# Preparing the gates of an LSTM-like attention one chunk first, the rest on GpSimd and ScalarE

## Chip, cores and metric

The kernel runs on one core of a Trainium2 chip. The metric is the time of one execution in device microseconds (us), lower is better; a time of the kernel is the median of several executions.

## What is computed

Three layers run one after the other. The first is a gated linear attention (mLSTM) over batch 4, 8 heads, 768 tokens, head size 40; its output (3072 tokens of 320 values) goes through a routed mixture of 8 experts, and that through a "soft" mixture with 32 slots. The change touches only the first layer's start.

```python
for t in range(S):                      # attention, S = 768
    m_new = np.maximum(f_gate[:, :, t] + m, i_gate[:, :, t])
    f_stab = np.exp(f_gate[:, :, t] + m - m_new)
    i_stab = np.exp(i_gate[:, :, t] - m_new)
    m = m_new
    C = f_stab[:, :, None, None] * C + i_stab[:, :, None, None] * np.einsum('bhd,bhe->bhde', vt, kt)
    n = f_stab[:, :, None] * n + i_stab[:, :, None] * kt
    h_tilde = np.einsum('bhde,bhe->bhd', C, qt)
    denom = np.maximum(np.abs(np.einsum('bhd,bhd->bh', n, qt)[:, :, None]), 1.0)
    y[:, :, t] = 1.0 / (1.0 + np.exp(-o_gate[:, :, t])) * h_tilde / denom
# then x = y by token; moe: top-1 of 8 experts (320 -> 1024 -> 320); moe2: soft mixture, 32 slots
```

## The kernel before

**Tiling.** The attention is done in chunks: C = 6 chunks of P = 128 tokens, for each of B = 4 batches, so NT = 24 steps. Step i is chunk i // 4 and batch i % 4, all eight heads at once. `gates` is one tile in SBUF of which the rows 0 to 31 (one for each batch and head) hold the f gate (`gf`), the i gate (`gi`) and what is made of them (`gg`, `gG`, `gr`, `gm`), 768 columns each.

**Gate preparation.** VectorE (lines 833 to 847) waits for both gates from memory, runs a scan of 768 columns (`gm`, the running maximum), makes the log decay `gg`, runs a second scan that starts anew at each chunk (`gG`), and makes the source term `gi` and the term to the chunk's end `gr`. Each of these eight instructions waits for the one before. Then it makes `head_of` and `batch_of` (masks from the identity matrix `ident`, that GpSimd writes first), and splits `gG` and `gi` into a rounded high part and a low part for TensorE: ScalarE writes the high parts (lines 711, 712), VectorE the low ones (853, 856) and a copy (855). From the split gates of one chunk VectorE (for later chunks GpSimd, `expand_gates`) fills `exp_rows` and `exp_cols`, the two operands of the product that gives the log decays between all pairs of tokens of a chunk. GpSimd fills the constant halves of both (lines 474, 476). ScalarE also exponentiates `gr` and `gf` (713, 714); TensorE turns these into columns (`gate_columns`, lines 1236 to 1247), and VectorE copies them out (869, 870) and signals `g_ready`.

**One step of the loop.** Each engine runs its own list of instructions, and semaphores tie them. For step i: TensorE `exponents(i)` (L1165, two products of 512 columns), ScalarE `decays` (L657), GpSimd `mask_decays` (L522), TensorE `scores(i)` (L1177), VectorE `weigh(i)` (L884: scores times decays), TensorE `outputs(i)` (L1194; from chunk 1 on also L1188), VectorE `numerators` (L897 to 901) and `denominators` (L909), GpSimd `gate_times_den` (L530, 531), VectorE `gate_reciprocal` (L875), GpSimd `finish_x` (L515), TensorE `x_transpose` (L1211). The state: GpSimd `state_values` (L499, needs `g_ready`), TensorE `new_state` (L1205), VectorE `next_state` (L919, 921), ScalarE `state_blocks` (L677). On TensorE the turn i of the loop holds exponents(i+1), scores(i), outputs(i-1), new_state(i-1), x_transpose(i-3) in this order; the gate columns come in turn 0 behind scores(0). On VectorE and GpSimd the code ahead of the loop ends with the wait for `g_ready`: VectorE's first `weigh` and GpSimd's `value_ones(0)` (L491) come behind it.

SyncE issues all loads of q, k, v and o (three buffers, step i+3 waits for the end of step i) and, between them, the expert weights. The matmuls of `scores` and `outputs` are fp32; each stands in the trace as two instructions.

Of the kernel before, what the change touches and what calls it, by code (L numbers as in the profile page):

```python
# [20 lines left out]
ALU = mybir.AluOpType  # L21
# [8 lines left out]
P = 128  # L30
# [16 lines left out]
def build(nc, i_gate, f_gate, qk_rows, kvo_rows, w_gate, phi, w1_main, w1_rest, w2, v1_main, v1_rest, v2, out):  # L47
# [24 lines left out]
    with ExitStack() as ctx:  # L72
# [60 lines left out]
        tdecay = gates[:, 3 * S:3 * S + 2 * C * BH].rearrange("p (a c h) -> p a c h", a=2, c=C)  # L133
        sdecay = gates[:, 3 * S + 384:3 * S + 480].rearrange("p (n c) -> p n c", c=C)
        end_decay = gates[0:BH, 3 * S + 480:3 * S + 672].rearrange("p (a n c) -> p a n c", a=2, c=C)
# [75 lines left out]
        lgT = sin_[:, 0:P]  # L211

# [81 lines left out]
        g_high, masks_ready, exp_const, exp_first, exp_next = sem("g_high"), sem("masks_ready"), sem("exp_const"), sem("exp_first"), sem("exp_next")  # L294
# [17 lines left out]
        blocks_clear = sem("blocks_clear")  # L312
# [31 lines left out]
        STATES = NT - B  # L344

# [112 lines left out]
        def _(pool):  # L458
# [12 lines left out]

            pool.wait_ge(masks_ready, 1)
            for n in range(2):
                g.tensor_copy(exp_rows[n][HD:P], head_of[HD:P, :].unsqueeze(2).broadcast_to([HD, H, P])).then_inc(exp_const, 1)
                pool.wait_ge(exp_const, 2 * n + 1)
                g.tensor_copy(exp_cols[n][0:HD], batch_of[0:HD, :].unsqueeze(2).broadcast_to([HD, B, P])).then_inc(exp_const, 1)
                pool.wait_ge(exp_const, 2 * n + 2)
            for n in range(B):
                g.memset(blocks[n], 0.0).then_inc(blocks_clear, 1)
# [38 lines left out]
            def mask_decays(i):  # L518

                pool.wait_ge(dec_raw, i + 1)  # L520
                d = dec[i % 2]
                g.affine_select(out=d, in_=d, compare_op=ALU.is_ge, fill=0.0, base=0,  # L522
                                pattern=[[0, 2], [0, NP], [1, P]], channel_multiplier=-1).then_inc(dec_ready, 1)

# [8 lines left out]
            def expand_gates(c):  # L533
# [3 lines left out]
                pool.wait_ge(w_ready, B * (c - 1) + 1)  # L537
                ch.step(g.tensor_tensor(exp_rows[c % 2][0:HD], split_gates[0:HD, c * P:(c + 1) * P].unsqueeze(1).broadcast_to([HD, H, P]),
# [15 lines left out]
            mask_decays(0)  # L554
            pool.wait_ge(g_ready, 1)
            for i in range(NT + 2):
                c, b = ORDER[min(i, NT - 1)]
                if i < NT:
                    value_ones(i)
# [6 lines left out]
                if i + 1 < NT:  # L566
                    mask_decays(i + 1)
# [81 lines left out]
        def _(act):  # L649
# [19 lines left out]
            def state_blocks(i):  # L669

                c, b = ORDER[i]
                if i == 0:
                    act.wait_ge(blocks_clear, B)
# [36 lines left out]
            act.wait_ge(g_scan, 1)  # L710
            s.activation(split_gates_r[0:BH, :], gG[:, :], ACT.Copy).then_inc(g_high, 1)
            s.activation(source_high[0:BH, :], gi[:, :], ACT.Copy).then_inc(g_high, 1)
            s.activation(gr[:, :], gr[:, :], ACT.Exp).then_inc(g_exp, 1)
            s.activation(gf[:, :], gG[:, :], ACT.Exp).then_inc(g_exp, 1)
            decays(0)
            for i in range(NT + 3):
                if i + 1 < NT:
                    decays(i + 1)
# [111 lines left out]
        def _(dve):  # L830
# [3 lines left out]
            ch.step(v_.memset(gr[:, :], 1.0))  # L834
            ch.step(v_.memset(gr[:, :].rearrange("p (c t) -> p c t", c=C)[:, :, 0:1], 0.0))
            dve.wait_ge(gates_in, 32)

            ch.step(v_.tensor_tensor_scan(gm[:, 1:S + 1], gf[:, :], gi[:, :], NEG, ALU.add, ALU.max))
            ch.step(v_.tensor_tensor(gg[:, :], gf[:, :], gm[:, 0:S], ALU.add))
            ch.step(v_.tensor_tensor(gg[:, :], gg[:, :], gm[:, 1:S + 1], ALU.subtract))  # L840
            ch.step(v_.memset(gg[:, 0:1], 0.0))
            ch.step(v_.tensor_tensor_scan(gG[:, :], gr[:, :], gg[:, :], 0.0, ALU.mult, ALU.add))
            ch.step(v_.tensor_tensor(gi[:, :], gi[:, :], gm[:, 1:S + 1], ALU.subtract))
            ch.step(v_.tensor_tensor(gi[:, :], gi[:, :], gG[:, :], ALU.subtract))
            G_end = gG[:, :].rearrange("p (c t) -> p c t", c=C)[:, :, P - 1:P]
            v_.tensor_tensor(gr[:, :].rearrange("p (c t) -> p c t", c=C), gi[:, :].rearrange("p (c t) -> p c t", c=C),
                             G_end.broadcast_to([BH, C, P]), ALU.add).then_inc(g_scan, 1)
# [4 lines left out]
            dve.wait_ge(g_high, 1)  # L852
            v_.tensor_tensor(split_gates[BH:2 * BH, :], gG[:, :], split_gates[0:BH, :], ALU.subtract)
            dve.wait_ge(g_high, 2)
            v_.tensor_copy(split_gates[2 * BH:3 * BH, :], source_high[0:BH, :].bitcast(F32))
            ch.step(v_.tensor_tensor(split_gates[3 * BH:4 * BH, :], gi[:, :], source_high[0:BH, :].bitcast(F32), ALU.subtract))
# [8 lines left out]
            for a in range(2):  # L865
                v_.tensor_tensor(end_decay[:, a, :, :], eG_end.broadcast_to([BH, BH // 2, C]),
                                 pair[:, a, :].unsqueeze(2).broadcast_to([BH, BH // 2, C]), ALU.mult).then_inc(g_parts, 1)
# [714 lines left out]
```

## Time and profile before

| what | us |
|---|---|
| median of 3 executions | 586.22 |
| lowest and highest | 584.45, 593.98 |
| the profiled execution, its own time | 585.13 |
| span of its profile | 583.3 |

So 1.8 us of the profiled execution lie outside the span. Engines busy over the span: TensorE 87% (507.0 us), GpSimd 56%, VectorE 56%, ScalarE 33%. The attention takes the span up to about 178 us, the routing up to about 210 us, the rest is the two mixtures. A row of the timeline has the start in us from the span's start, the duration in us, the engine and line, the operation and its tiles with partitions x columns, the count of instructions merged, and in brackets how long the engine sat idle before and what ended it. PEclk in a table of stretches is the clock that the records say TensorE was granted, 1.00 being 2.4 GHz and 0.50 being 1.2 GHz.

### The profile page before, as it was taken

Reading aid. Unit: us, or ns where it says so; the run is one execution under the profiler, and the core shown is the slowest. Engines: PE = TensorE matmul, PEld = TensorE weight load, DVE = VectorE, ACT = ScalarE, POOL = GpSimd, SP = SyncE. Lnnn points to the kernel's source line nnn. Section 1 sums busy time; section 2 is a strip of 40 time slices with the busy share of each in tenths; the row PEclk is TensorE's granted clock in tenths of the full one; section 3 lists DMA queues with packets and bytes.
Section 4 is the critical chain, followed back from the end, with each engine's and each line's share of the span. In section 5 each row is a group of like instructions: output and inputs, shape, how many; then the busy total and the mean of one; then the engine's idle time right before and its main releaser. Section 6 shows DMA issues by size and latency. Waiting matters only on the chain.

```text
span 583.3 us, 11329 instructions
## 1 busy us (share of the span) xinstructions
PE 507.0 (87%) x3819; PEld 429.3 (74%) x3820; DVE 326.4 (56%) x547; ACT 193.9 (33%) x424; POOL 327.0 (56%) x301
## 2 busy tenths in 40 slices
PE   0599999999993379999999999999999999979583
PEld 0388888888782368989898889889889899863222
DVE  7446687876865927435856666664654333342113
ACT  2234644646632303232323232323232323220003
POOL 2466878778775056549994959592596332102000
PEclk9999999999976569999999999999999999988897
DMA  7026898888720033456232424240411740039947
GB/s 213 0 67 226 244 310 257 275 253 268 247 85 22 0 93 102 114 147 188 104 127 87 144 82 149 71 160 11 147 67 33 248 159 6 3 110 347 319 157 270
DMA packets 30239, 86.22 MB, mean 148 GB/s; under 512 B 4720, under 2 KB 15072, under 8 KB 28160
## 3 DMA queue, kind: packets, MB, share of 16 engines
q1 hardware_dynamic: 23408, 75.07, 40.2%
q0 software_dynamic: 2480, 5.59, 3.7%
q10 hardware_dynamic: 4320, 5.15, 2.5%
q8 instruction: 20, 0.33, 0.2%
q14 instruction: 11, 0.09, 0.1%
HBM read 72.67 MB, written 8.37 MB: 139 GB/s over the span
## 4 chain that ended last, share of the span: by engine, by line
PE 62%; DVE 17%; issue 8%; POOL 7%; DMA 3%; ACT 1%; SPq 0%; DVEq 0%; POOLq 0%; ACTq 0%
PE bank L1335 7%; PE bank L1337 6%; PE bank L1336 6%; PE bank L1318 5%; PE bank L1320 4%; PE bank L1319 4%; PE bank L1346 4%; PE bank L1211 4%; PE bank L1194 3%; DVE ys L884 3%; PE bank L1360 3%; DVE gates L1041 3%; POOL hb L531 2%; PE bank L1464 2%; PE bank L1322 2%
## 5 line engine op out<-in xcount | busy, mean ns | idle before, releaser
L1335 PE MATMUL bank<-W_high,h_high 128*128 x248 | 79.1, 319 | 2.0 <-DVE h_low L1066 2.0
L627 POOL TENSOR_TENSOR W_high<-W,ones 128x3072 fp32r<-128x3072 f32 (+1 forms) x12 | 58.6, 4884 | 38.7 <-PE bank L1337 38.7
L1337 PE MATMUL bank<-W_low,h_high 128*128 x248 | 76.4, 308 | 0.0
L1336 PE MATMUL bank<-W_high,h_low 128*128 x248 | 76.4, 308 | 0.0
L593 POOL TENSOR_TENSOR W_low<-W,W_high 128x3072 fp32r<-128x3072 f32 (+1 forms) x12 | 74.8, 6237 | 0.9
L777 ACT ACTIVATE h_high<-bank 128x512 fp32r<-128x512 f32 x62 | 33.7, 595 | 122.9 <-PE bank L1346 118.7
L875 DVE RECIPROCAL hb<-hb 128x320 f32<-128x320 f32 x24 | 51.7, 2153 | 27.7 <-POOL hb L531 27.7
L636 POOL DMA_INDIRECT combine_slots<-gates,back_i x31 | 29.8, 961 | 60.4 <-ACT gates L765 36.1
L1022 DVE TENSOR_TENSOR yc<-bank,slot_gate 128x320 f32<-128x320 f32 x31 | 15.2, 491 | 74.9 <-PE bank L1337 74.9
L1318 PE MATMUL bank<-W_high,x_high 128*128 x124 | 52.4, 422 | 4.9 <-DVE x_high L1049 2.5
L1041 DVE TENSOR_TENSOR gates<-gates,rmx (+1 forms) x31 | 53.0, 1712 | 0.0
L1194 PE MATMUL bank<-ys 128*128 128x82 f32 (+1 forms) x384 | 52.8, 298 | 0.0
L1194 PEld LDWEIGHTS bank<-ys 128*128 128x128 f32 x384 | 51.3, 215 | 0.8 <-issue 0.7
L1054 DVE TENSOR_SCALAR hb<-bank 128x512 f32<-128x512 f32 x31 | 21.3, 687 | 53.9 <-PE bank L1322 53.9
L1320 PE MATMUL bank<-W_low,x_high 128*128 x124 | 49.1, 396 | 0.0
L1319 PE MATMUL bank<-W_high,x_low 128*128 x124 | 49.0, 395 | 0.0
L1335 PEld LDWEIGHTS bank<-W_high,h_high 128*128 128x128 f32 x248 | 46.6, 188 | 2.8 <-issue 2.8
L1336 PEld LDWEIGHTS bank<-W_high,h_low 128*128 128x128 f32 x248 | 46.6, 188 | 0.0
L1337 PEld LDWEIGHTS bank<-W_low,h_high 128*128 128x128 f32 x248 | 46.5, 187 | 0.0
L610 POOL DMA_INDIRECT ys<-x_tokens,slot_i x29 | 31.2, 1077 | 25.6 <-DMA ys<-x_tokens,slot_i 22.5
L1066 DVE TENSOR_TENSOR h_low<-bank,h_high 128x512 fp32r<-128x512 f32 x62 | 39.7, 680 | 5.2 <-ACT h_high L777 5.1
L1165 PE MATMUL bank<-exp_rows,exp_cols 128*128 128x512 f32 x48 | 20.1, 505 | 22.1 <-DVE exp_cols L860 19.6
(245 smaller groups left out, 1082.3 us busy)
## 6 DMA issues: line engine op xcount, KB each, us to landing
ys<-in_kvo_rows_dram SPq DMA_DIRECT2D x24, 484.0 KB, 5.6
ys<-in_qk_columns_dram SPq DMA_DIRECT2D x24, 448.0 KB, 4.4
W<-in_moe_w_rows_dram SPq DMA_DIRECT2D x8, 1280.0 KB, 9.0
W<-in_moe_w_main_dram SPq DMA_DIRECT2D x8, 1024.0 KB, 6.4
W<-in_moe_w_rows_dram SPq DMA_DIRECT2D x10, 640.0 KB, 9.9
W<-in_moe_w_main_dram SPq DMA_DIRECT2D x10, 512.0 KB, 5.7
xs<-ys ACTq DMA_DIRECT2D x29, 160.0 KB, 2.1
W<-in_moe_w_rest_dram SPq DMA_DIRECT2D x16, 256.0 KB, 6.5
```

What stands on the lines that cost most here:

```text
L593: g.tensor_tensor(W_low[:, w], W[:, w], W_high[:, columns(e % 2, part_)].bitcast(F32), ALU.subtract).then_inc(w_split[part_], 1)
L627: g.tensor_tensor(W_high[:, columns(e % 2, part_)], w, ones[:, 0:1].broadcast_to(list(w.shape)), ALU.mult).then_inc(high_ready, 1)
L875: v_.reciprocal(eo[i % 3], eo[i % 3]).then_inc(recip_ready, 1)
L1041: v_.tensor_tensor(a(cexp), a(lg2), m.unsqueeze(2).broadcast_to([P, 1, SLOTS]), ALU.subtract).then_inc(c_in, 1)
L1066: v_.tensor_tensor(h_low[:, 4 * g:4 * g + 4, :], bank[2 + g][:, :].rearrange("p (k t) -> p k t", k=4), h_high[:, 4 * g:4 * g + 4, :].bitca ...
L1194: last = mm(bank[5][:, h * DA:z * DA], pr[i % 2][h % 2][:, h // 2, :], vt[i % 3][:, h:z, :].rearrange("p h d -> p (h d)"), start=True, sto ...
L1318: mm(dst, x_high[n][:, kk, :], high, start=(kk == 0), stop=False)
L1319: mm(dst, x_low[n][:, kk, :], high, start=False, stop=False)
L1320: mm(dst, x_high[n][:, kk, :], w1_at(W_low, slot, kk, half_, P), start=False, stop=False)
L1335: mm(dst, h_high[:, kk, :], high, start=(kk == 0), stop=False)
L1336: mm(dst, h_low[:, kk, :], high, start=False, stop=False)
L1337: last = mm(dst, h_high[:, kk, :], w2_at(W_low, slot, kk), start=False, stop=(kk == NF - 1))
```

## The change

The first chunk's 128 columns (`FIRST`) and the other 640 (`REST`) are prepared apart. VectorE makes the masks before the gates arrive, scans `gm` over all 768 columns, then works on FIRST alone up to `exp_rows` and `exp_cols` of chunk 0. GpSimd does the elementwise steps of REST, VectorE only the second scan of it. ScalarE writes the high parts of FIRST, does the decays of steps 0 and 1, then the exponentials and the high parts of REST. The low parts of REST, the end decays and the copies that lead to `g_ready` move into VectorE's loop, behind `denominators(0)`; the gate columns move on TensorE from turn 0 to turn 1, behind `outputs(0)`. The copy at line 855 becomes a third ScalarE instruction. TensorE starts with 13 products of `ident` with itself, 256 columns each, whose result nobody reads. `tdecay` and `sdecay` move to another part of `gates`, `end_decay` into `sin_`. The rest of the kernel is as it was.

```diff
+        FIRST, REST, ALL = slice(0, P), slice(P, S), slice(0, S)
+        after = lambda t: gm[:, t.start + 1:t.stop + 1]
@@ gpsimd, ahead of the loop
             pool.wait_ge(masks_ready, 1)
-            for n in range(2):
-                g.tensor_copy(exp_rows[n][HD:P], head_of[HD:P, :].unsqueeze(2).broadcast_to([HD, H, P])).then_inc(exp_const, 1)
...
+            exponent_sides(0)
+            pool.wait_ge(g_scan, 1)
+            ch.step(g.tensor_tensor(gg[:, REST], gf[:, REST], gm[:, REST], ALU.add))
+            g.tensor_tensor(gg[:, REST], gg[:, REST], after(REST), ALU.subtract).then_inc(g_rest, 1)
+            ch.step(g.tensor_tensor(gi[:, REST], gi[:, REST], after(REST), ALU.subtract))
+            pool.wait_ge(g_scan, 3)
+            ch.step(g.tensor_tensor(gi[:, REST], gi[:, REST], gG[:, REST], ALU.subtract))
+            g.tensor_tensor(gr.rearrange("p (c t) -> p c t", c=C), gi.rearrange("p (c t) -> p c t", c=C),
+                            G_end.broadcast_to([BH, C, P]), ALU.add).then_inc(g_rest, 1)
...
+            mask_decays(0)
+            pool.wait_ge(dec_ready, 1)
+            exponent_sides(1)
             for n in range(B):
-                g.memset(blocks[n], 0.0).then_inc(blocks_clear, 1)
+                g.memset(blocks[n], 0.0).then_inc(pads_ready, 1)
...
-            mask_decays(0)
+            value_ones(0)
+            mask_decays(1)
             pool.wait_ge(g_ready, 1)
@@ scalar
-            act.wait_ge(g_scan, 1)
-            s.activation(split_gates_r[0:BH, :], gG[:, :], ACT.Copy).then_inc(g_high, 1)
-            s.activation(source_high[0:BH, :], gi[:, :], ACT.Copy).then_inc(g_high, 1)
-            s.activation(gr[:, :], gr[:, :], ACT.Exp).then_inc(g_exp, 1)
-            s.activation(gf[:, :], gG[:, :], ACT.Exp).then_inc(g_exp, 1)
+            act.wait_ge(g_scan, 2)
+            high_parts(FIRST)
             decays(0)
+            decays(1)
+            act.wait_ge(g_rest, 2)
+            s.activation(gr, gr, ACT.Exp).then_inc(g_exp, 1)
+            s.activation(gf, gG, ACT.Exp).then_inc(g_exp, 1)
+            high_parts(REST)
@@ vector, in the loop
                     numerators(i - 1)
                     denominators(i - 1)
+                if i == 1:
+                    rest_of_gates()
@@ tensor
+            def keep_warm(n, free):
+                for _ in range(n):
+                    mm(free[:, 0:2 * P], ident[:, :], ident[:, :].unsqueeze(1).broadcast_to([P, 2, P]), start=True, stop=True)
             pe.wait_ge(consts, 1)
+            keep_warm(13, bank[6])
             exponents(0)
             for i in range(NT + 3):
...
-                if i == 0:
-                    gate_columns()
                 if 1 <= i <= NT:
                     outputs(i - 1)
+                if i == 1:
+                    gate_columns()
```

VectorE's part of the diff is clearer as the order of its instructions. First the engine's list of before, from the second scan to the end decays (a scan is printed as SCALAR_TENSOR_TENSOR here):

```order
L842 SCALAR_TENSOR_TENSOR gates<-gates 32x768
L843 TENSOR_TENSOR gates<-gates 32x768
L844 TENSOR_TENSOR gates<-gates 32x768
L846 TENSOR_TENSOR gates<-gates 32x768
L849 TENSOR_REDUCE head_of<-ident 128x8
L851 TENSOR_REDUCE batch_of<-ident 128x4
L853 TENSOR_TENSOR split_gates_r<-gates,split_gates_r 32x768
L855 COPY split_gates_r<-source_high 32x768
L856 TENSOR_TENSOR split_gates_r<-gates,source_high 32x768
L858 TENSOR_TENSOR exp_rows_53<-split_gates_r,head_of 64x1024
L860 TENSOR_TENSOR exp_cols_55<-split_gates_r,batch_of 64x512
L866 TENSOR_TENSOR gates<-gates,ident 32x96 x2
```

In the change, VectorE from the first scan to the second scan of REST:

```order
L869 SCALAR_TENSOR_TENSOR gates<-gates 32x768
L871 TENSOR_TENSOR gates<-gates 32x128
L872 TENSOR_TENSOR gates<-gates 32x128
L873 MEMSET gates 32x1
L874 SCALAR_TENSOR_TENSOR gates<-gates 32x128
L875 TENSOR_TENSOR gates<-gates 32x128
L876 TENSOR_TENSOR gates<-gates 32x128
L881 TENSOR_TENSOR split_gates_r<-gates,split_gates_r 32x128
L883 TENSOR_TENSOR split_gates_r<-gates,source_high 32x128
L888 TENSOR_TENSOR exp_rows_53<-split_gates_r,head_of 64x1024
L890 TENSOR_TENSOR exp_cols_55<-split_gates_r,batch_of 64x512
L893 SCALAR_TENSOR_TENSOR gates<-gates 32x640
```

All between the first scan and the operands of chunk 0 has 128 columns now. What VectorE does behind it, up to the copies that give `g_ready`, in the change:

```order
L920 TENSOR_TENSOR ys<-bank,arena 128x512 x4
L937 COPY ys<-bank 128x328
L945 SCALAR_TENSOR_TENSOR den<-ys 128x8
L901 TENSOR_TENSOR sin_<-gates,ident 32x96 x2
L881 TENSOR_TENSOR split_gates_r<-gates,split_gates_r 32x640
L883 TENSOR_TENSOR split_gates_r<-gates,source_high 32x640
L905 COPY gates<-bank 128x384
L906 COPY gates<-bank 128x96
```

Both first `weigh` (L920, two instructions each), and the first numerators and denominators, stand ahead of it now. GpSimd ahead of its loop, in the change (before, the four casts came first and together, then the memsets, then the mask):

```order
L476 CAST exp_rows_53<-head_of 64x1024
L478 CAST exp_cols_55<-batch_of 64x512
L484 TENSOR_TENSOR gates<-gates 32x640
L485 TENSOR_TENSOR gates<-gates 32x640
L486 TENSOR_TENSOR gates<-gates 32x640
L488 TENSOR_TENSOR gates<-gates 32x640
L489 TENSOR_TENSOR gates<-gates 32x768
L496 AFFINE_SELECT arena<-arena 128x1024
L476 CAST exp_rows_54<-head_of 64x1024
L478 CAST exp_cols_56<-batch_of 64x512
L503 MEMSET blocks_low 128x328 x3
L503 MEMSET arena 128x328
```

Five instructions on the gates are new there, and the second pair of casts and the memsets stand behind the first mask. Before, neither the memsets nor the casts stood between VectorE and anything that it waited for.

## Rows read from the trace of the kernel before

**Rows 1.** Timeline, first 13 us: start, duration, engine, line, operation

```profile
3.69 1.75 DVE L838 TENSOR_TENSOR_SCAN gates<-gates 32x768 f32<-32x768 f32 x1 [1.81 <-DMA gates<-in_i_gate_dram]
5.48 0.95 DVE L839 TENSOR_TENSOR gates<-gates 32x768 f32<-32x768 f32 x1
...
12.27 0.84 ACT L711 ACTIVATE split_gates_r<-gates 32x768 fp32r<-32x768 f32 x1 [10.18 <-DVE gates L846]
```

**Rows 2.** Timeline, 12.8 to 19.5 us, VectorE and GpSimd side by side

```profile
12.79 1.03 POOL L474 CAST exp_rows<-head_of 64x1024 fp32r<-64x1024 f32 x1 [10.19 <-DVE batch_of L851]
...
13.14 1.49 DVE L853 TENSOR_TENSOR split_gates_r<-gates,split_gates_r 32x768 f32<-32x768 f32 x1 [0.42 <-ACT split_gates_r L711]
...
15.53 1.69 DVE L856 TENSOR_TENSOR split_gates_r<-gates,source_high 32x768 f32<-32x768 f32 x1
16.48 1.22 POOL L476 CAST exp_cols<-batch_of 64x512 fp32r<-64x512 f32 x1
...
18.78 0.69 DVE L860 TENSOR_TENSOR exp_cols<-split_gates_r,batch_of 64x512 fp32r<-64x512 f32 x1
```

**Rows 3.** Chain that ended last, 19 to 59 us: start, duration, what

```profile
19.57 1.21 PE bank L1165 x2
...
20.80 1.09 ACT arena L657 x2
...
25.23 1.41 PE bank L1242 x12
26.64 0.97 PE bank L1245 x4
...
28.11 0.26 DVE gates L870
...
28.40 1.30 DVE ys L884 x2
...
31.91 3.56 PE bank L1194 x16
35.48 1.19 PE bank L1205 x16
36.67 1.15 PE bank L1165 x2
...
44.59 1.15 PE bank L1165 x2
...
53.34 0.85 PE bank L1165 x2
...
58.44 0.47 PE bank L1165 x2
```

**Rows 4.** Stretches: PE, PEld, DVE, ACT, POOL busy, PEclk, DMA share, GB/s

```profile
30.00:40.00 10.00, 10.00 (x67) 8.74 (x68) 4.56 (x7) 4.39 (x10) 5.70 (x8) 1.00 0.21 60
...
164.00:166.00 2.00, 0.76 (x10) 0.55 (x10) 1.97 (x5) 1.07 (x3) 2.00 (x4) 1.00 0.00 0
166.00:168.00 2.00, 2.00 (x22) 1.88 (x20) 0.81 (x3) 0.35 (x1) 1.54 (x4) 0.74 0.26 90
```

**Rows 5.** GpSimd's groups by line and shape, first 60 us: busy us, mean ns

```profile
L522 POOL TENSOR_SCALAR_AFFINE_SELECT arena<-arena 128x1024 f32<-128x1024 f32 x6 | 6.6, 1097 | 1.6 <-ACT arena L657 1.6
L499 POOL TENSOR_TENSOR ys<-ys,gates 128x328 f32<-128x328 f32 x6 | 4.4, 735 | 0.8
...
L538 POOL TENSOR_TENSOR exp_rows<-split_gates_r,head_of 64x1024 fp32r<-64x1024 f32 x1 | 1.9, 1890 | 0.1
...
L479 POOL MEMSET blocks_low<- 128x328 f32 x3 | 1.0, 380 | 0.1
...
L481 POOL MEMSET xs<- 128x64 f32 x3 | 0.5, 150 | 0.1
```

**Rows 6.** Timeline of TensorE, router's first and sixth set of four products

```profile
171.80 0.42 PE L1227 MATMUL bank<-xT,wg 128*32 128x128 f32 x1
...
172.87 0.42 PE L1227 MATMUL bank<-yT,wg 128*32 128x128 f32 x1
```

More of the change, by code:

```diff
@@ L557, in _ @@
                 c, b = ORDER[min(i, NT - 1)]
-                if i < NT:
+                if 0 < i < NT:
                     value_ones(i)
@@ L565, in _ @@
                     finish_x(i - 2)
-                if i + 1 < NT:
+                if 0 < i and i + 1 < NT:
                     mask_decays(i + 1)
@@ L833, in _ @@
             v_.memset(gm[:, 0:1], NEG)
[L834 to L847, printed above, removed]
+            ch.step(v_.memset(gr, 1.0))
+            ch.step(v_.memset(gr.rearrange("p (c t) -> p c t", c=C)[:, :, 0:1], 0.0))
             dve.wait_ge(consts, 1)
@@ new lines, in _ @@
+            v_.tensor_tensor_scan(gm[:, 1:S + 1], gf, gi, NEG, ALU.add, ALU.max).then_inc(g_scan, 1)
+            dve.wait_ge(g_scan, 1)
+            ch.step(v_.tensor_tensor(gg[:, FIRST], gf[:, FIRST], gm[:, FIRST], ALU.add))
+            ch.step(v_.tensor_tensor(gg[:, FIRST], gg[:, FIRST], after(FIRST), ALU.subtract))
+            ch.step(v_.memset(gg[:, 0:1], 0.0))
+            ch.step(v_.tensor_tensor_scan(gG[:, FIRST], gr[:, FIRST], gg[:, FIRST], 0.0, ALU.mult, ALU.add))
+            ch.step(v_.tensor_tensor(gi[:, FIRST], gi[:, FIRST], after(FIRST), ALU.subtract))
@@ new lines, in _, with low_parts @@
+            v_.tensor_tensor(gi[:, FIRST], gi[:, FIRST], gG[:, FIRST], ALU.subtract).then_inc(g_scan, 1)
+            dve.wait_ge(g_scan, 2)
+            def low_parts(t, n):
+                dve.wait_ge(g_high, 3 * n + 1)
+                v_.tensor_tensor(split_gates[BH:2 * BH, t], gG[:, t], split_gates[0:BH, t], ALU.subtract)
+                dve.wait_ge(g_high, 3 * n + 2)
+                return v_.tensor_tensor(split_gates[3 * BH:4 * BH, t], gi[:, t], source_high[0:BH, t].bitcast(F32), ALU.subtract)
@@ L857, in _ @@
+            ch.step(low_parts(FIRST, 0))
+            dve.wait_ge(g_high, 3)
             dve.wait_ge(masks_ready, 1)
-            v_.tensor_tensor(exp_rows[0][0:HD], split_gates[0:HD, 0:P].unsqueeze(1).broadcast_to([HD, H, P]),
+            v_.tensor_tensor(exp_rows[0][0:HD], split_gates[0:HD, FIRST].unsqueeze(1).broadcast_to([HD, H, P]),
                              head_of[0:HD, :].unsqueeze(2).broadcast_to([HD, H, P]), ALU.mult)
-            v_.tensor_tensor(exp_cols[0][HD:P], split_gates[HD:P, 0:P].unsqueeze(1).broadcast_to([HD, B, P]),
+            v_.tensor_tensor(exp_cols[0][HD:P], split_gates[HD:P, FIRST].unsqueeze(1).broadcast_to([HD, B, P]),
```

74 lines of the change are left out of this document (41 added, 33 removed).

## Prediction, before the changed kernel was run

> **What bounds the kernel now.** I read the table of engines first: TensorE is busy 87% of the span, but that says nothing of the start. The timeline of the first 20 us shows the start as one string of dependent work. VectorE's first scan starts at 3.69, when the gates have landed, and ends at 5.44 [rows 1]; six 768-column instructions of 0.95 us or 1.75 us and a tiny memset follow, and ScalarE can start at 12.27 [rows 1]. Then come the low parts and the operands of chunk 0, up to 19.47 [rows 2], and TensorE's first product starts at 19.57 [rows 3]. The chain of waits then goes over the decays, the gate columns, the copies that give `g_ready` (28.37, the end of L870), the first `weigh` at 28.40 and, from about 30 us on, TensorE without a gap: outputs(0) at 31.91, new_state(0) at 35.48, turn 2 at 36.67 and turn 3 at 44.59 [rows 3]. In that stretch TensorE is the bound: 10.00 busy of 10.00 us [rows 4].
>
> It is also slow there. Exponents take 1.15 us at 36.67 and at 44.59, 0.85 at 53.34 and 0.47 at 58.44 [rows 3]. The records of the clock say 1.00 for 30 to 40 us [rows 4], but by the durations TensorE ran at the lower of its two levels until about 54 us, after more than 20 us of gapless work. A turn took 44.59 - 36.67 = 7.92 us there, against 5.10 for the one in which the level rose (53.34 to 58.44) [rows 3].
>
> So there are two things to win: the time until the chain reaches turn 2, and the turns at the low level.
>
> **The change, part by part.** *Masks first.* Both reductions move ahead of the gates' landing. The gates land at 3.69 anyway, so the 0.6 us are hidden; they free GpSimd's casts to start at about 3.3.
>
> *The first chunk alone.* A VectorE instruction with two SBUF inputs takes 0.95 us for 768 columns [rows 1] and 0.69 for 512 [rows 2]: about 0.16 + 0.00103 a column, so 0.29 for 128. A 128-column scan is 1.75/6 plus a fixed part, about 0.40. Undisturbed, the six instructions on FIRST end at 5.5 + 4 x 0.29 + 0.40 + 0.06 + gaps = 7.3.
>
> They will hardly be undisturbed. L853 has the columns of L839, but took 1.49 instead of 0.95; it started at 13.14, and GpSimd's cast ran until 13.82, so it ended (14.63) about its own length behind the cast's end [rows 2]. L856 took 1.69. The cast L476 that started at 16.48 took 1.22 for 512 columns where L474 takes 1.03 for 1024: it ended 0.48 behind L856's end at 17.22 [rows 2]. They take turns, each waiting for the other to end. The Trainium skill (SBUF — State Buffer, Who interferes with whom) says the same: VectorE with two SBUF inputs and a GpSimd instruction that reads SBUF exclude each other for the whole instruction. By that rule, which the rows bear out, putting REST on GpSimd "meanwhile" is paid by the first chunk.
>
> GpSimd's price: 735 ns for 328 columns and 1890 for 1024 [rows 5], so 0.19 + 0.00166 a column: 1.25 for 640, 1.47 for 768. With turns taken: the cast until 4.3, VectorE's scan until 6.0, the second cast 6.55, add(FIRST) 6.8, GpSimd 8.0, sub 8.25, GpSimd 9.5, scan 9.9, GpSimd 11.1, the last two subtractions 11.7. ScalarE's three 128-column copies (0.84 for 768 [rows 1], taken as 0.3 each) and VectorE's low parts bring it to 12.7, exp_rows (1.23) and exp_cols (0.69) to 14.65. TensorE's exponents(0) start at 14.75 instead of 19.57. If the engines don't disturb each other it is 10.3. I take 14.75.
>
> *Throwaway products.* They need `consts` (about 2.65). The router's products, at the low level, follow each other every (172.87 - 171.80)/5 = 0.214 us for 128 columns [rows 6]. 13 x 2 x 0.43 = 11.1 us, until 13.75 at the low level; half of that, until 8.2, at the high one. Either is before 14.75: they cost nothing. They cost up to 3.4 us of TensorE's start if the operands come at 10.3, and then GpSimd, below, hides it.
>
> *From there to new_state(0)*, at the low level. Exponents(0) 15.95, decays (1.09 [rows 3]) 17.05, exponents(1) 18.4, scores(0) 20.4 (scores(1) lay between the end of weigh(0) at 29.70 and outputs(0) at 31.91, 2.2 at most [rows 3]; I take 2.0). GpSimd: VectorE's REST scan (1.75 x 640/768) ends at 16.2, then 1.25 + 1.47 = 19.0, mask(0) 1.10 [rows 5] = 20.15, two casts of 1.5 = 21.8, four memsets of 0.38 and seven of about 0.15 [rows 5] = 24.4, value_ones(0) 24.5, mask(1) 25.6. Outputs(0) waits for value_ones(0), so TensorE idles from about 23.8 and runs outputs(0), 3.56 us [rows 3], until 28.1. VectorE: weigh(0) 21.8, weigh(1) 27.0 (1.30 each [rows 3]), numerators 28.65, denominators 28.85, end decays 29.35, low parts of REST 2 x 0.82 = 31.1, copies 31.9 = `g_ready`. TensorE's gate columns, 1.41 + 0.97 [rows 3], end at 30.5 beneath this. That `g_ready` is 3.5 us *later* than before. But what stood behind it (weigh(0), scores(1), outputs(0)) is done already: state_values(0) 0.73 [rows 5], and new_state(0) starts at 32.8 instead of 35.48. Queued behind VectorE's new waits is next_state(0) only, which comes later anyhow; behind GpSimd's `g_ready` wait stands state_values(0), the one on the path.
>
> Gain: 35.48 - 32.8 = 2.7 us. If nothing is disturbed, GpSimd's string starts 4.4 us earlier and `g_ready` comes at 27.5: gain 7.1. These are the two ends of this term.
>
> *The clock.* Will the 13 products give a high level to the loop? The level rises somewhere in their run, I think: they are denser than anything before 54 us. It has to survive from their end to about 32.8, with TensorE idle from about 11 to 14.75, between exponents and decays, from 23.8 to 24.5 and from 30.5 to 32.8. Before, a stretch with 0.76 us of work in 2.00 (164 to 166) was followed by a fall: 0.74 granted in the next 2 us, both levels mixed [rows 4]. So I expect a low level at turn 2. The level then rises by itself, as before, when x_transpose joins exponents and scores, at the end of turn 3. I take this at the same turn, so the term is zero; one turn of difference is 7.92 - 5.10 = 2.8 us either way. Of the clock the Trainium skill (TensorE: Matmul & The Clock Gate, Part 1) says that sustained busy work releases the higher level within microseconds and that an idle stretch takes it back. The second half agrees with these rows, the first doesn't: gapless work from 30 us on did not release it for 24 us. By the page the loop itself would run high soon after it starts, which is rival 2's time.
>
> *What follows* the attention hangs on no fixed time: weights are issued by steps, and routing waits for the last step. A gain at turn 2 stays. The loads of steps 3 on wait for c_done, which only comes earlier.
>
> **Sum.** 585.13 (the profiled execution) - 2.7 = 582.4. The median of before is 1.1 above that execution, the three times spread 584.45 to 593.98, so the median could as well be 583.5.
>
> **Rivals.**
> 1. *The engines don't take turns* on the gates. For it: the disturbed rows are all casts against VectorE, none is of two TENSOR_TENSORs. Against: L853 and L856. Time: 585.13 - 7.1 = 578.0.
> 2. *The high level holds, or comes back before turn 2.* Outputs(0) ends 1.7 us earlier, new_state(0) starts at 31.5 and ends at 32.2, 4.5 ahead; turns 2 and 3 take 2 x 5.10 instead of 16.67 (36.67 to 53.34), 6.5 more. Time 574.1. For it: denser filler; against: the idle stretches above.
> 3. *Slower: the low level lasts longer.* The place is TensorE at turns 4 and 5. Turn 2 starts earlier, and a rise that comes a turn later costs 2.8 us. One such turn gives everything back (585.2); two give 588.0, on the slower side. It decides from the first such turn. For it: it stayed low through three turns before; against: with x_transpose in the turn it rose at once.
> 4. *`g_ready` comes so late that nothing is won*: it would have to come at 34.6, 2.7 us more than worked out, by further turns with GpSimd. Time 585.
>
> **How the numbers follow.** The forecast (580 to 584.5) 0.56; rival 1 0.16; rival 2 0.10; rival 3 0.13; rival 4 0.05. The range leaves out most of rival 2 and the worst half of rival 3: 575.0 to 588.5. 2% of the median, about what a measurement of this kernel can tell, is 11.7 us: below 574.5 only rival 2 (with a little of rival 1), 0.10; above 597.9 more than five such turns, 0.03; within, 0.87.
>
> **What would show it.** Right: in the timeline of after, GpSimd's 640-column instructions and VectorE's 128-column ones alternate, the latter lasting over 1 us; exponents(0) near 14.75; a granted clock of 0.50 in some stretch between 12 and 32 us; outputs(0) near 24.5 and 3.5 us long; new_state(0) near 32.8; exponents of 1.15 us in turns 2 and 3. Wrong: VectorE's 128-column instructions at 0.3 us each and operands at 10.3 (rival 1); outputs(0) of 1.9 us (rival 2); exponents of 1.15 us beyond turn 4 (rival 3).

## The result, and the profile of the changed kernel

Twenty executions of each kernel: 586.83 us before, 584.03 us after (medians). The ratio of the two is 0.9952, with a 95% interval of 0.9931 to 0.9973: 2.8 us faster (1.6 to 4.0), within the 2% that were called "the same". The forecast was 582.4, the sum's gain 2.7; the time came out 1.6 above the forecast because the sum started from an execution (585.13) that lies 1.7 below the median of before. A ratio is taken over the executions within 1.5% of the fastest of their kernel, which leaves out 593.98 of before and one of after that took 972.47 us, and of some kernels below up to half; the medians are over all executions.

The profiled execution of after is a poor example of the total: it took 588.12 us (span 586.4), the slowest of the nineteen that count. Its start is as good as any. The chain that ended last, from VectorE's first scan on (start, duration, what):

```profile
4.03 2.02 DVE gates L869
...
12.36 1.22 DVE exp_rows L888
13.59 0.69 DVE exp_cols L890
...
14.31 1.49 DVE gates L893
...
15.93 1.54 POOL gates L488
...
17.54 1.47 POOL gates L489
19.01 1.07 POOL arena L496
...
24.61 0.13 POOL ys L515
...
24.88 3.62 PE bank L1237 x16
...
31.93 0.18 DVE gates L906
...
32.19 0.75 POOL ys L523
...
33.07 1.26 PE bank L1248 x16
34.33 1.15 PE bank L1208 x2
...
42.25 1.15 PE bank L1208 x2
...
51.00 0.85 PE bank L1208 x2
...
59.46 0.85 PE bank L1208 x2
```

The operands of chunk 0 are ready at 14.28 (19.47 before, [rows 2]), but TensorE's first product is not on the chain: from 14.3 to 24.9 it runs over VectorE's scan of REST (L893) and GpSimd's list. Outputs(0) (L1237) start at 24.88 instead of 31.91, `g_ready` comes at 32.1 instead of 28.37 (the gate columns now stand behind outputs(0)), new_state(0) (L1248) starts at 33.07 instead of 35.48, and turn 2 at 34.33 instead of 36.67 [rows 3]: 2.3 us won.

VectorE and GpSimd take turns, as the timeline of the same stretch shows:

```profile
6.54 1.53 POOL L484 TENSOR_TENSOR gates<-gates 32x640 f32<-32x640 f32 x1
6.62 1.59 DVE L872 TENSOR_TENSOR gates<-gates 32x128 f32<-32x128 f32 x1
...
8.14 1.31 POOL L485 TENSOR_TENSOR gates<-gates 32x640 f32<-32x640 f32 x1
...
8.36 1.37 DVE L874 TENSOR_TENSOR_SCAN gates<-gates 32x128 f32<-32x128 f32 x1
9.42 1.42 POOL L486 TENSOR_TENSOR gates<-gates 32x640 f32<-32x640 f32 x1
9.77 1.22 DVE L875 TENSOR_TENSOR gates<-gates 32x128 f32<-32x128 f32 x1
...
11.02 0.28 DVE L876 TENSOR_TENSOR gates<-gates 32x128 f32<-32x128 f32 x1
```

128 columns take 1.59, 1.37 and 1.22 us while GpSimd works, and 0.28 when it has stopped. L869, the scan, has both inputs in SBUF as well; it took 2.02 instead of L838's 1.75 [rows 1], behind a cast.

What the throwaway products did to the clock stands in the table of stretches of after (PE, PEld, DVE, ACT, POOL busy, then PEclk, DMA share, GB/s):

```profile
8.00:12.00 4.00, 2.25 (x11) 1.64 (x9) 3.40 (x6) 0.64 (x3) 2.76 (x3) 1.00 1.04 273
12.00:16.00 4.00, 1.22 (x2) 0.50 (x2) 3.70 (x5) 0.58 (x2) 0.07 (x1) 0.62 0.29 73
16.00:33.00 17.00, 12.45 (x68) 10.33 (x68) 6.05 (x12) 7.97 (x15) 9.80 (x20) 0.50 0.00 1
33.00:50.00 17.00, 16.93 (x116) 14.90 (x116) 8.78 (x12) 5.41 (x12) 13.82 (x28) 0.50 0.57 183
50.00:64.00 14.00, 14.00 (x100) 12.12 (x99) 8.21 (x10) 6.39 (x14) 7.85 (x14) 0.62 0.54 177
```

The granted clock falls to 1.2 GHz at about 13 us, 0.62 being a mixture of both levels, and stays there until about 60.7 us. Now that a fall is on record, the records also say plainly what the durations alone said before, where 1.00 stood for this stretch [rows 4].

**Why this execution took longer all the same.** Before, the level rose in the turn that starts at 53.34; here the same turn starts at 51.00 and stays low (exponents of the next turn, 59.46, still take 0.85 on the chain), so exponents(8) start at 70.85 instead of 69.23. The start's gain is gone there. Later the level is low once more, in a wait for weights of the last layer, and this time for longer. The stretch in before and then in after:

```profile
545.00:565.00 20.00, 12.73 (x118) 4.00 (x114) 0.91 (x2) 1.69 (x4) 0.00 (x0) 0.83 0.77 245
```

```profile
545.00:565.00 20.00, 12.74 (x74) 2.67 (x66) 0.69 (x1) 1.69 (x4) 0.00 (x0) 0.66 0.81 262
```

The difference of 0.83 and 0.66 granted over 20 us is worth 3.4 us at the high level, and TensorE got through 118 instructions in the one and 74 in the other. From the first product of the first expert to the end of the span lie 371.7 us in before (211.6 to 583.3) and 375.0 in after (211.4 to 586.4), with the same code. The clock isn't the whole of such differences: in the profile of a_nofill, one of the variants below, the same stretch took 374.7 us with 0.97 granted, as before (371.7 with 0.97). These differences between executions of the same code are about as large as the change's effect, and the reason that it took twenty of each to see it.

### The profile page after: what moved, and what is told of

The parts are those of the page before. It is cut to its first block, busy times and chain, and to the rows that moved or that the text cites. A ratio compares the mean times of both kernels' runs of the same rounds, so it can differ in the third digit from the quotient of the medians.

```text
span 586.4 us, 11396 instructions
## 1 busy us (share of the span) xinstructions
PE 517.9 (88%) x3845; PEld 435.9 (74%) x3846; DVE 320.5 (55%) x548; ACT 195.2 (33%) x428; POOL 334.3 (57%) x306
## 4 chain that ended last, share of the span: by engine, by line
PE 49%; DVE 16%; POOL 12%; DMA 11%; issue 9%; ACT 1%; SPq 0%; POOLq 0%; DVEq 0%; ACTq 0%
DMA ys<-x_tokens,slot_i 8%; PE bank L1379 6%; PE bank L1381 5%; PE bank L1380 5%; PE bank L1362 4%; PE bank L1363 3%; PE bank L1364 3%; PE bank L1390 3%; DVE ys L920 3%; PE bank L1254 3%; PE bank L1237 3%; PE bank L1508 3%; POOL hb L548 2%; DVE gates L1079 2%; PE bank L1404 2%
## 5 line engine op out<-in xcount | busy, mean ns | idle before, releaser
L656 POOL DMA_INDIRECT combine_slots<-gates,back_i x31 | 29.8, 960 | 60.7 <-ACT gates L792 37.7
L1237 PE MATMUL bank<-ys 128*128 128x82 f32 (+1 forms) x384 | 52.8, 298 | 1.2 <-POOL ys L515 1.2
L1237 PEld LDWEIGHTS bank<-ys 128*128 128x128 f32 x384 | 51.3, 215 | 2.1 <-issue 2.1
L1079 DVE TENSOR_TENSOR gates<-gates,rmx (+1 forms) x31 | 48.8, 1576 | 0.0
L1220 PEld LDWEIGHTS bank<-ys 48*128 48x128 f32 x384 | 27.8, 217 | 14.2 <-issue 13.1
```

The source lines that it names most:

```text
L1079: v_.tensor_tensor(a(cexp), a(lg2), m.unsqueeze(2).broadcast_to([P, 1, SLOTS]), ALU.subtract).then_inc(c_in, 1)
L1237: last = mm(bank[5][:, h * DA:z * DA], pr[i % 2][h % 2][:, h // 2, :], vt[i % 3][:, h:z, :].rearrange("p h d -> p (h d)"), start=True, sto ...
```

## The experiments

Each kernel's profile gives the places in the table, its executions the median, and the ratio is to executions of the kernel before beside it. In brackets stands how many executions there are and, where it is less, how many of them are in the ratio. Turn 2 starts with exponents(3). "First expert" is the first product of the first mixture. All variants of the changed kernel, and the variant of the kernel before, load TensorE's expert numbers with bounds (a bounded load and a register move in place of one load).

| kernel | exponents(0) | turn 2 | exponents(8) | first expert | median us (n, in the ratio) | ratio to before [95%] |
|---|---|---|---|---|---|---|
| before | 19.6 | 36.6 | 69.2 | 211.6 | 586.83 (20, 19) | |
| after | 14.3 | 34.3 | 70.9 | 211.4 | 584.03 (20, 19) | 0.9952 [0.9931, 0.9973] |
| a_same | 14.3 | 34.3 | 71.1 | 211.6 | 585.04 (12, 9) | 0.9949 [0.9913, 0.9984] |
| a_nofill | 14.4 | 34.3 | 67.1 | 209.0 | 584.72 (12, 7) | 0.9927 [0.9893, 0.9960] |
| a_rest_later | 11.2 | 35.2 | 67.9 | 209.7 | 585.07 (12) | 0.9973 [0.9946, 1.0000] |
| a_hold | 14.2 | 32.2 | 61.3 | 203.9 | 578.91 (6) | 0.9870 [0.9825, 0.9915] |
| b_fill33 | 19.8 | 32.4 | 63.0 | 204.0 | 584.61 (12, 10) | 0.9968 [0.9933, 1.0004] |
| a_clear_later | 14.3 | 33.0 | 69.7 | 210.3 | 585.74 (12, 11) | 0.9962 [0.9924, 1.0000] |
| a_gates_early | 14.3 | 30.8 | 63.9 | 205.7 | 579.63 (6) | 0.9881 [0.9833, 0.9929] |
| a_best | 14.3 | 27.6 | 55.7 | 197.1 | 576.88 (6, 5) | 0.9863 [0.9808, 0.9918] |
| a_best2 | 14.3 | 27.6 | 55.7 | 199.9 | 579.72 (6, 3) | 0.9773 [0.9713, 0.9832] |
| a_gates_hold | 14.3 | 27.6 | 58.3 | 200.1 | 580.49 (6, 4) | 0.9862 [0.9807, 0.9917] |

The runs were made in three groups, each on a chip of its own and with executions of before beside it: the median of before was 586.06 beside the first four variants (a_same, a_nofill, a_rest_later, a_hold), 585.85 beside b_fill33, a_clear_later, a_gates_early and a_best, and 586.35 beside a_best2 and a_gates_hold. Medians of different groups are compared through these.

**a_same: the control.**

> The changed kernel as it is, except that TensorE's 31 loads of an expert number in the first mixture stand as a bounded load and a register move. All my variants of the changed kernel have this, so this one is what they are compared with. My theory: the attention's start is the same as in the profile of the changed kernel (exponents(0) about 14.3 us, new_state(0) about 33.1), the time within 1 us of its median of 584.0, so 2 to 4 below the kernel before. Rival: the register instructions cost TensorE something in the mixture (31 x 0.1 = 3 us), and the kernel is no faster than before.

The start is the same to 0.02 us and the ratio too (0.9949 against 0.9952). By the medians over all executions it gains less, 1.0 us (585.04 against 586.06), so the size of the change's gain is known to a microsecond or two and no better. The register instructions cost nothing that shows beyond that. Its profile even repeats after's late rise of the level: exponents(8) at 71.1.

**a_nofill: do the 13 throwaway products bring anything?**

```diff
-            keep_warm(13, bank[6])
             exponents(0)
```

> The changed kernel without the 13 throwaway products. My theory: they are done at 10.3 us, exponents(0) start at 14.3 whatever they do, and the higher clock level that they bring (about 6 to 13 us) is gone before anything useful runs. So exponents(0), outputs(0) and new_state(0) at the same places within 0.1 us and the time within 1 us of a_same. Rival (the products are what the change gains): 2 to 3 us slower than a_same, with the level rising a turn later.

Exponents(0) at 14.37, outputs(0) at 24.87, new_state(0) at 33.06: no place moved by more than 0.04 us, and the ratio is 0.9927 where the control has 0.9949, the intervals overlapping. The products bring nothing that can be seen. (The level rose a turn earlier in this profile, at about 52.5, without them; in a_rest_later it rose at 53.1 with them, so one profile of each decides nothing here.)

**a_rest_later: what does the taking of turns cost?**

```diff
             exponent_sides(0)
             pool.wait_ge(g_scan, 1)
+            pool.wait_ge(exp_first, 1)
```

> The changed kernel, but GpSimd starts on columns 128 to 767 only when the operands of chunk 0 are done (it waits for exp_first as well), so nothing disturbs VectorE's 128-column instructions. My theory (they take turns, which costs chunk 0 about 4 us, and the string on GpSimd that leads to outputs(0) hides it): the five 128-column instructions last 0.3 to 0.4 us each, exponents(0) at about 10.5, but GpSimd's first mask at 19.6 to 20.5 where it was at 18.97, outputs(0) at 24.5 to 26; time within 1.5 us of a_same. Rival (turn-taking is what holds the start back): new_state(0) 3 to 4 us earlier and the time 3 to 4 below a_same.

Undisturbed, the instructions on 128 columns are short. Timeline of VectorE, then of GpSimd, in this kernel:

```profile
6.62 0.28 DVE L873 TENSOR_TENSOR gates<-gates 32x128 f32<-32x128 f32 x1
...
7.05 0.41 DVE L875 TENSOR_TENSOR_SCAN gates<-gates 32x128 f32<-32x128 f32 x1
7.50 0.28 DVE L876 TENSOR_TENSOR gates<-gates 32x128 f32<-32x128 f32 x1
...
14.20 2.59 DVE L894 TENSOR_TENSOR_SCAN gates<-gates 32x640 f32<-32x640 f32 x1 [3.13 <-POOL gates L486]
```

```profile
14.13 1.31 POOL L487 TENSOR_TENSOR gates<-gates 32x640 f32<-32x640 f32 x1
16.93 1.52 POOL L489 TENSOR_TENSOR gates<-gates 32x640 f32<-32x640 f32 x1 [1.49 <-DVE gates L894]
...
19.96 1.09 POOL L497 TENSOR_SCALAR_AFFINE_SELECT arena<-arena 128x1024 f32<-128x1024 f32 x1
```

The operands are ready at 11.07 instead of 14.28, so turns cost chunk 0 3.2 us. The throwaway products end only then, and exponents(0) start at 11.18. But GpSimd's first mask comes at 19.96 instead of 18.97, outputs(0) at 25.86 instead of 24.88, and turn 2 a microsecond later than in the control. The time is the same within the measurement. The turns are a real cost to chunk 0, at a place where it is hidden: what GpSimd has to do ahead of outputs(0) stays, and its list is what the chain follows. This variant also makes GpSimd start 4.7 us later, so it shows that an earlier chunk 0 alone brings nothing, and not what the start would be without turns.

**a_hold: is the low level a cost, and can fillers prevent it?** Fillers in every wait of the start, into a bank that is free until turn 3.

```diff
-            keep_warm(13, bank[6])
+            keep_warm(20, bank[2])
             exponents(0)
+            keep_warm(2, bank[2])
...
+                if i == 1:
+                    keep_warm(5, bank[2])
                 if i < NT:
                     scores(i)
+                if i == 1:
+                    keep_warm(4, bank[2])
...
                     gate_columns()
+                    keep_warm(6, bank[2])
```

> The changed kernel with throwaway products (256 columns each) in all of TensorE's waits of the start: 20 instead of 13 ahead of exponents(0), 2 behind it, 5 ahead of scores(1), 4 behind it, 6 behind the gate columns. They fit into the waits at the higher level; at the lower one they take double and push outputs(0) and new_state(0) back by some 4 us. My theory (the low level in turns 2 to 4 costs 2.4 us a turn and more, and it is low only because TensorE idled between 10 and 33 us): the level stays high from about 6 us on, turns 2 and 3 take 5.1 to 5.6 us instead of 7.92, new_state(0) at 31.5 to 32.5, the time 8 to 12 us below a_same. Rival (the loop's own work doesn't keep the level): the level falls in turns 0 to 2 all the same, time within 2 us of a_same or up to 4 above.

The level rises at about 6.2 us and is not lost. Stretches of this kernel:

```profile
16.00:33.00 17.00, 15.46 (x118) 12.40 (x120) 6.27 (x13) 7.65 (x15) 11.21 (x22) 1.00 0.00 1
33.00:50.00 17.00, 13.63 (x156) 11.71 (x156) 11.24 (x15) 8.27 (x19) 14.70 (x32) 1.00 0.81 254
```

It comes to 578.91, and all six executions lie between 577.2 and 581.9: the difference to the control's median is 6.1 us, below the 8 to 12 that I expected. The mechanism holds, its size doesn't. Turns 2 and 3 are as short as hoped. Timeline of TensorE, exponents(3) and exponents(5):

```profile
32.17 0.73 PE L1208 MATMUL bank<-exp_rows,exp_cols 128*128 128x512 f32 x2
...
42.03 0.72 PE L1208 MATMUL bank<-exp_rows,exp_cols 128*128 128x512 f32 x2
```

In the same view of before they stand at 36.60 and 52.99 ([rows 3], another view, has 36.67 and 53.34). So a_hold is 4.4 us ahead at turn 2 and 11.0 ahead at turn 4. At exponents(8) it is 7.9 ahead (61.28 against 69.23): turns 4 and 5 take 6.63 and 6.90 us here, where before, at the high level by then, needs 5.20 and 5.52. The chain of this kernel shows who takes the rest; it has left TensorE for GpSimd and VectorE:

```profile
34.33 1.89 POOL exp_rows L557
36.29 1.05 POOL exp_cols L559
...
38.34 0.81 POOL xs L539
39.15 1.04 POOL arena L496
...
40.48 0.72 POOL hb L548
41.20 0.15 POOL ones_bf L593
```

and in turns 4 and 5 TensorE now waits ahead of scores(4) and scores(5) for VectorE's weigh of the step before (by the timeline it is idle for 1.93 and 1.32 us there; the view of the waits from 32 to 60 us gives the sum, the count and the longest):

```profile
PE bank L1220 <- DVE ys L920: 3.3, 2, 1.9
```

From turn 2 to exponents(8) it takes 29.1 us (32.17 to 61.28). With the low level until 52.5 (a_nofill) it takes 32.9. So against the changed kernel the high level is worth 2.1 us ahead of turn 2 (34.26 to 32.17) and 3.8 from there to exponents(8), 6 in all.

**b_fill33: the clock alone, on the kernel before.**

```diff
             pe.wait_ge(consts, 1)
+            keep_warm(33, bank[2])
             exponents(0)
```

> The kernel before, with one edit of the change and nothing else of it: 33 throwaway products of 256 columns ahead of exponents(0), enough to keep TensorE busy until its first operands come at 19.5 us (and TensorE's expert numbers loaded with bounds). My theory (the low clock level in the first turns is a cost of its own, apart from the gates' preparation): the level is high from about 7 us on and stays, since before TensorE has no long wait behind 19.57; turn 2 starts at 31 to 33 instead of 36.67, the time is 5 to 8 us below the kernel before, more than the whole change of the gates gave. Rival (the 1.3 us waits between exponents and decays are enough for a fall): the level falls between 20 and 32 us, time within 2 us of before.

In its profile the result lies in between, in the time it is the rival's. Turn 2 starts at 32.4, 4.2 us earlier than in before, and the first expert at 204.0, 7.6 earlier. But the level was lost once more between 29 and 43 us:

```profile
16.00:33.00 17.00, 14.17 (x107) 11.92 (x106) 8.19 (x14) 4.97 (x11) 9.44 (x22) 0.88 0.00 1
33.00:50.00 17.00, 17.00 (x145) 14.66 (x145) 11.77 (x15) 8.44 (x19) 13.74 (x30) 0.71 0.70 216
```

and the ratio is only 0.9968, with an interval that reaches 1, the median 1.2 us below before's. The profile was one of the best executions: it had a mean granted clock of 0.937, the other eleven had 0.913 to 0.929. Behind the fillers TensorE had waits of 1.27 and 1.57 us ahead of the fall at 29; a_hold fills those places and did not fall there. My theory was right on turn 2 in the profile and wrong on the time: 5 to 8 us were expected. That the low level costs time is shown by a_hold, not by this run's median.

**a_clear_later: are the memsets on the way?**

```diff
-            exponent_sides(1)
-            for n in range(B):
-                g.memset(blocks[n], 0.0).then_inc(pads_ready, 1)
...
             value_ones(0)
             mask_decays(1)
+            pool.wait_ge(dec_ready, 2)
+            exponent_sides(1)
+            for n in range(B):
+                g.memset(blocks[n], 0.0).then_inc(pads_ready, 1)
```

> The changed kernel, with GpSimd's second pair of casts and its memsets (4.5 us in all) moved behind value_ones(0) and mask(1), where GpSimd waits for g_ready for 6 us anyway. My theory (they stand on the way to outputs(0), and outputs(0) leads to g_ready): outputs(0) start as soon as scores(1) are done, at 23.7 instead of 24.88, g_ready, new_state(0) and turn 2 1.2 us earlier, turn 2 at 33.1. Time 1 to 1.5 below a_same, as far as the turn in which the clock level rises doesn't hide it (2.8 us a turn). Rival (GpSimd isn't what outputs(0) wait for): nothing moves.

Outputs(0) follow scores(1) at once, at 23.61, and turn 2 starts at 33.01: 1.24 us, as expected. In the median it doesn't show (585.74; ratio 0.9962, the control's 0.9949): the level rose late in its profile too (59.8), and a microsecond is below what the executions' spread allows.

**a_gates_early: the gate columns ahead of outputs(0).** On top of a_clear_later:

```diff
+                if i == 1:
+                    gate_columns()
                 if 1 <= i <= NT:
                     outputs(i - 1)
-                if i == 1:
-                    gate_columns()
...
+                if i == 1:
+                    rest_of_gates()
                 if i < NT:
                     weigh(i)
```

> a_clear_later, and the gate columns on TensorE ahead of outputs(0) instead of behind, with VectorE's end decays, low parts and copies ahead of weigh(1). My theory (behind outputs(0) they wait for a 3.6 us product that they don't need, and g_ready gates new_state(0)): g_ready at 26 to 27 instead of 32.1, TensorE without a gap from scores(1) on, turn 2 at 30.4 to 31.5 instead of 34.3. Time 3 to 4 us below a_same. Rival (weigh(1) behind them is late instead): turn 2 no earlier than 33.

Timeline of this kernel:

```profile
23.62 1.49 PE L1286 MATMUL bank<-ident,gates 32*128 32x32 f32 x12
...
24.92 1.14 PE L1289 MATMUL bank<-sin_,half 32*128 32x96 f32 x4
...
26.00 3.64 PE L1238 MATMUL bank<-ys 128*128 128x82 f32 x16
...
26.58 0.25 DVE L907 COPY gates<-bank 128x96 f32<-128x96 f32 x1
...
29.56 1.26 PE L1249 MATMUL bank<-ys 128*64 128x82 f32 x16
```

`g_ready` comes at 26.8 instead of 32.1, TensorE has no gap from 21.6 on, new_state(0) starts at 29.56 and turn 2 at 30.75: 3.5 us earlier than in the control; 2.3 of these come from the order (a_clear_later had 33.01), 1.2 from the memsets. The ratio is 0.9881 [0.9833, 0.9929], the median 579.63. That is 5.4 below the control by the medians and 4.0 by the ratios, where 3 to 4 was expected. In the profile the level also rose earlier (49.6 us against 61.3), which makes 7.2 us at exponents(8) out of 3.5 at turn 2, so a part of the time may be the clock's. This is what the change left behind: it did REST's work in the waits, and then put its signal behind a 3.6 us product that doesn't need it.

**a_best and a_best2: both together,** with GpSimd's memsets and turn-2 constants in its 5 us wait for the second scan.

```diff
+            for n in range(B):
+                g.memset(blocks[n], 0.0).then_inc(blocks_clear, 1)
...
+            ch.step(g.memset(ones_bf[:, :], 1.0))
...
             pool.wait_ge(g_scan, 3)
...
-            keep_warm(13, bank[6])
+            keep_warm(20, bank[2])
             exponents(0)
+            keep_warm(2, bank[2])
```

> a_gates_early with throwaway products in TensorE's waits (20 ahead of exponents(0), 2 behind, 5 ahead of scores(1), 2 behind outputs(0)), and with GpSimd's memsets, and the constants that it made in turn 2 (1.9 us), in its 5 us wait for VectorE's second scan. My theory: the level stays high from about 6 us on, turn 2 starts at 27 to 28.5, GpSimd, which bounds the turns at the high level, has 1.9 us less in turn 2; time 4 to 8 us below a_hold, 571 to 575. Rival (the turns at the high level are bound by GpSimd and VectorE alone, so the earlier start is lost there): within 2 us of a_hold.

> a_best again, on the chip and beside the runs of a_gates_hold: a_best came to 576.9 of six executions that lay between 574.1 and 586.5, too wide for its place against a_hold (578.9). If the attention's 14.5 us earlier end is kept, 572 to 577 again and a ratio to before of 0.978 to 0.988. If the routing and the mixtures lose it again, 578 to 582.

Turn 2 starts at 27.57 with the level high (TensorE's timeline):

```profile
24.05 1.98 PE L1238 MATMUL bank<-ys 128*128 128x82 f32 x16
25.85 1.11 PE L1195 MATMUL bank<-ident 128*128 128x256 f32 x4
26.89 0.75 PE L1249 MATMUL bank<-ys 128*64 128x82 f32 x16
27.57 0.74 PE L1209 MATMUL bank<-exp_rows,exp_cols 128*128 128x512 f32 x2
```

Exponents(8) come at 55.7, 5.6 us ahead of a_hold and 13.5 ahead of before; the first expert at 197.1 and 199.9. The medians of six are 576.88 and 579.72, the twelve together have 577.5, between 8 and 9 us below the 585.85 and 586.35 of before beside them. That is the lowest of all kernels here, below both before and after. Both times lie above what was expected (571 to 575, then 572 to 577): turn 2 and the level came as foretold, the time did not. (579.72 lies in the 578 to 582 that were given for the case that the later layers lose the start's gain again.) The ratio 0.9773 of a_best2 rests on the three fastest of its six; its median makes 0.989. Against a_hold (578.9) the two medians fall on either side, so that it beats a_hold is not shown; its executions lie between 571.9 and 587.6, far wider than a_hold's. Of the 14.5 us that the profile of a_best won up to the first expert, 11.0 reached the end of the span; against a_hold it was 6.8 ahead at the first expert and 3.1 at the end. Where the rest goes is not shown.

**a_gates_hold: the order and the clock without GpSimd's relief.** It is a_gates_early with a_best's fillers.

> a_gates_early with the throwaway products of a_best, but GpSimd's memsets and constants as in a_gates_early: it splits a_best into the order of the gates with the clock, and GpSimd's relief. My theory: the level stays high from 6 to 9 us on, turn 2 starts at 27.5 to 29, the time is 5 to 7 us below the kernel before that is beside it and 1 to 3 above a_best2, since turns 2 to 5 at the high level are bound by GpSimd. Rival (GpSimd isn't the bound of these turns): the same time as a_best2, and step 8 at the same place (55.7 us).

Turn 2 at the same 27.6, exponents(8) at 58.3, 2.6 us behind a_best2's. Two things are mixed in that: the constants (1.9 us on GpSimd), and a fall of the level between 41 and 48 us that this kernel had and a_best didn't (0.80 granted from 33 to 50 us against 1.00). The fall came right behind this wait:

```profile
40.16 1.39 PE L1221 MATMUL bank<-ys 48*128 48x128 f32 x16 [1.94 <-DVE ys L921]
```

The same wait of the same turn was 1.95 us in a_best and 1.93 in a_hold, and neither lost the level there. So the relief is not separated from the fall. The medians, 580.49 and 579.72, don't tell them apart either; 580.49 is 5.9 below before, as expected.

## Why the prediction came out as it did

The gain was foretold at 2.7 us and measured at 2.8 (1.6 to 4.0). The term that was worked out, the earlier start, is shown: 2.4 us at new_state(0). That the total agrees so closely is in part luck. In the two profiles of this kernel, after and a_same, the gain was lost again by exponents(8), and the control's medians give 1.0; in a_nofill's profile it was kept (2.1 ahead).

- *Bound of the start, and the string that sets it*: right. The sum's places against the profile of after: exponents(0) 14.75 and 14.33, mask(0) done 20.15 and 20.06, outputs(0) 24.5 and 24.88, `g_ready` 31.9 and 32.1, new_state(0) 32.8 and 33.07. Gain at new_state(0) 2.7 foretold, 2.4 measured. Two small errors cancel on the way: VectorE's scan of REST ended at 15.8 and not 16.2, and the GpSimd instruction behind it took 1.53 us and not 1.25. And weigh(0) ends at 21.45 by the sum's own terms (20.15 + 1.30), not at 21.8; nothing hung on it.
- *Taking turns*: right, and it made no difference to the total. I gave undisturbed engines a gain of 7.1 (rival 1, "GpSimd's string starts 4.4 us earlier"). a_rest_later is the nearest run to it: 3.2 us earlier operands, nothing at turn 2. It isn't rival 1 itself, since there the engines would have worked at the same time, which they did in no run here. The Trainium skill (SBUF — State Buffer, Who interferes with whom) has the rule, and 1.59 against 0.28 us for the same 128 columns agrees with it.
- *Throwaway products cost nothing and bring nothing*: right (a_nofill).
- *The level rises in them and is lost again before turn 2*: right, at 6.2 and 13.0. It was lost in the first empty stretch. The short waits behind might have been enough too: b_fill33 had none longer than 1.6 us and fell at 29.
- *"I take this at the same turn, so the term is zero"*: wrong for the profiled execution, where one turn more was low, as rival 3 described; its price of 2.8 us a turn is too small for the 3.96 by which exponents(8) lost ground (2.34 ahead at turn 2, 1.62 behind at exponents(8)). The price compared a low turn without x_transpose, 7.92 us; the one at stake has it, and took 8.46 in after against 5.20 in before (3.3), and the turn behind it, in which the level rose, took 6.22 against 5.52 (0.7). The control's profile lost 4.2. For the median of twenty the term is not known: after's profile had a mean granted clock of 0.907 and fourteen of the other eighteen that count had 0.912 or more, which suggests that most lost less. Which turn it is in each can't be read without their profiles.
- *Rival 2, a high level throughout, 574.1*: it did not happen, but a_hold makes it happen, and its places were right: turn 2 at 32.2 (32.17 measured), turns 2 and 3 in 2 x 5.10 us (9.86 measured), 11.0 us ahead at turn 4 (11.0). What was wrong is that the sum ends there, as if every later turn took as long as before. With turn 4 that early the chain goes over GpSimd and VectorE, turns 4 and 5 take 6.63 and 6.90 us instead of 5.20 and 5.52, and 7.9 of the 11.0 are left at exponents(8). The time was 7.2 below before (578.91 against 586.06).
- *A gain at turn 2 stays*: not so for after, whose profile was 2.3 ahead at turn 2, 1.6 behind at exponents(8) and 0.3 ahead at the first expert, with the clock's rise in between. A large gain stayed up to the first expert (for a_best against before 9.0 us at turn 2, 12.6 at exponents(23), 14.5 at the first expert). Behind it the same code took 371.5 to 376.6 us in the twelve profiles, which is enough to hide any small gain.

Left open: what decides in which turn the level rises by itself. In the profiles it came at 54.3, 60.7, 61.3, 52.5, 53.1, 59.8 and 49.6 us where nothing kept it up, each time behind the first or second x_transpose. No run separates that from where in the execution it falls. Open too is whether the whole 2.8 us of the total come from the start.

## What to carry to other kernels

When work is moved "meanwhile" onto GpSimd, list both engines' instructions with two SBUF inputs in one line, as if they were one engine, and follow the list that the chain takes: here the first chunk could be ready three microseconds earlier without bringing turn 2 forward. A signal that opens the next stage should not be queued behind a long product that it doesn't need: moving it up brought turn 2 forward by 2.3 us, as much as the whole change. Fillers for the clock paid only where they stood in the waits behind the first product too, and the level could still be lost later, in a wait that other executions passed without a fall. What they can bring is bounded by the engines that take over the chain, so price the later turns by those engines as well.

## What the runs showed of the hardware that was not expected

- Thirteen fp32 products of 256 columns took 7.55 us, with the level rising at 6.2 us; the level was gone again 2.8 us after their end, although exponents(0) was about to come.
- TensorE lost the high level at 29 us in b_fill33, behind waits of 1.27 and 1.57 us, and at 41 us in a_gates_hold, behind one of 1.94; in a_hold it kept the level for 150 us, with waits of 1.93 and 1.32 us among its products. The length of a wait alone did not tell whether the level would fall.
- Gapless fp32 work of the loop stayed at the low level for long: in a_clear_later TensorE was busy for 17.00 us of 17.00 from 33 to 50 us with 0.50 granted, and the level rose at 59.8.
- The same mixtures' code took 371.5 to 376.6 us. A wait for weights in which the level falls is part of it (0.83 granted in one execution and 0.66 in another over the same 20 us), but 371.7 and 374.7 us came with the same 0.97 granted.
- A scan with both inputs in SBUF waits for GpSimd like a two-input elementwise instruction: 2.59 instead of 1.48 us for 640 columns when it started beside one of GpSimd's.
